# Attention on one core: the 1e-9 of the softmax denominator comes from a preset column that a reduction adds

## The diff under test

The sums in `sm` get a second column, which a fill sets to 1e-9 once at the start of VectorE's program. ScalarE writes its sums to the first column only. `den` is now a reduction (addition) over the two columns, where it was an addition of a constant, in the coarse units with a multiplication by 4. That factor is now a multiplication by 1/4 in the instruction that takes the coarse output from PSUM to `odT`, which was a copy.

```diff
-        sm = sb("sm", A, [P, 4, 4])
+        sm = sb("sm", A, [P, 4, 4, 2])
...
-                                              accum_out=sm[0:PQ, n % 4, h:h + 1])
+                                              accum_out=sm[0:PQ, n % 4, h, 0:1])
...
-                                              bias=nm[0:lq, n % 4, h:h + 1], accum_out=sm[0:lq, n % 4, h:h + 1])
+                                              bias=nm[0:lq, n % 4, h:h + 1], accum_out=sm[0:lq, n % 4, h, 0:1])
...
                 if u < NDS:
-                    link(dve.tensor_scalar(den[0:PQ, n % 2, 0:2], sm[0:PQ, n % 4, 0:2], 1e-9, float(POOLF), ALU.add, ALU.mult))
+                    link(dve.tensor_reduce(den[0:PQ, n % 2, 0:2], sm[0:PQ, n % 4, 0:2, :], AX.X, ALU.add))
...
-                    link(dve.tensor_scalar_add(den[0:lq, n % 2, :], sm[0:lq, n % 4, :], 1e-9))
+                    link(dve.tensor_reduce(den[0:lq, n % 2, :], sm[0:lq, n % 4, :, :], AX.X, ALU.add))
...
-                        last = dve.tensor_copy(odT[rows, hb % 2, pr, j * PQ:(j + 1) * PQ],
-                                               ps_o[n % 2][rows, h * PQ:(h + 1) * PQ])
+                        last = dve.tensor_scalar_mul(odT[rows, hb % 2, pr, j * PQ:(j + 1) * PQ],
+                                                     ps_o[n % 2][rows, h * PQ:(h + 1) * PQ], 1.0 / POOLF)
...
+            link(dve.memset(sm[:, :, :, :], 1e-9))
             for h in range(2):
                 off = slice((1 - h) * D, (2 - h) * D)
                 zero = dve.memset(kB[off, :, :, h, :], 0.0)
```

## What the kernel has to compute

```python
def _attn_ref(q, k, v):                    # q, k, v: (4, 8, 576, 64)
    B, H, S, D = q.shape
    factor = 4
    Sd = S // factor
    scale = 1.0 / np.sqrt(D)

    def sm_attn(qq, kk, vv):
        s = scale * np.matmul(qq, kk.transpose(0, 1, 3, 2))
        s = s - np.max(s, axis=-1, keepdims=True)
        a = np.exp(s)
        a = a / (np.sum(a, axis=-1, keepdims=True) + 1e-09)
        return np.matmul(a, vv)
    q_d, k_d, v_d = (x.reshape(B, H, Sd, factor, D).mean(axis=3) for x in (q, k, v))
    out_up = np.repeat(sm_attn(q_d, k_d, v_d), factor, axis=2)      # coarse part
    mask = np.abs(pos[:, None] - pos[None, :]) < factor              # local part
    scores = np.where(mask, scale * np.matmul(q, k.transpose(0, 1, 3, 2)), -1000000000.0)
    scores = scores - np.max(scores, axis=-1, keepdims=True)
    attn = np.exp(scores)
    attn = attn / (np.sum(attn, axis=-1, keepdims=True) + 1e-09)
    return (out_up + np.matmul(attn, v)).astype(np.float32)
...
```

## The kernel as it stood

| | |
|---|---|
| time, median of three runs | 925.32 us |
| profiled execution: time, span | 929.35 us, 927.7 us |
| mean granted TensorE clock | 0.98 |
| TensorE (PE) busy | 867.4 us, 93% |
| VectorE (DVE) busy | 451.3 us, 49% |
| ScalarE (ACT) busy | 348.8 us, 38% |
| GpSimd (POOL) busy | 232.9 us, 25% |
| of the 20 us from 160 to 180 us: PE, DVE, ACT, POOL busy | 16.21, 18.66, 15.01, 16.28 us |

### One profiled run, no edit

The page is one execution under the profiler, slowest core; times in us unless marked ns, Lnnn a source line. Parts: engine busy times, 40 slices in busy tenths (PEclk is TensorE's granted clock), DMA queues, the critical chain, the costliest instruction groups (busy, mean ns, idle before and its releaser), DMA issues.

```text
span 927.7 us, 13440 instructions
## 1 busy us (share of the span) xinstructions
PE 867.4 (93%) x4511; PEld 720.5 (78%) x4512; DVE 451.3 (49%) x892; ACT 348.8 (38%) x876; POOL 232.9 (25%) x355
## 2 busy tenths in 40 slices
PE   5889889789899999999999969999999999999998
PEld 4676666657478788888877857899999889999997
DVE  5896987978663543345563537312122353121211
ACT  4666675754253453435563524111111121111110
POOL 6886776774322122111222110000000000000000
PEclk9899999999599999999999998999999999999999
DMA  9658775640152843255553513002010020000000
GB/s 157 110 101 202 151 134 135 137 145 12 52 184 81 277 141 139 82 181 192 204 180 115 193 64 129 1 1 69 1 35 35 1 68 1 1 35 1 35 1 35
DMA packets 94128, 88.44 MB, mean 95 GB/s; under 512 B 63213, under 2 KB 68991, under 8 KB 94079
## 3 DMA queue, kind: packets, MB, share of 16 engines
q1 hardware_dynamic: 90203, 75.21, 29.6%
q0 software_dynamic: 3840, 12.59, 4.1%
q10 hardware_dynamic: 36, 0.01, 0.0%
HBM read 72.31 MB, written 15.48 MB: 95 GB/s over the span
## 4 chain that ended last, share of the span: by engine, by line
PE 72%; DVE 12%; DMA 4%; issue 4%; POOL 3%; ACT 2%; SPq 1%; ACTq 0%; DVEq 0%; POOLq 0%
PE bank L1646 16%; PE bank L1648 16%; PE bank L1647 16%; PE bank L1698 4%; PE bank L1699 4%; PE bank L1705 4%; DMA stage<-in_moe_w 2%; PE bank L1689 2%; DVE xT L1143 2%; DVE kB L1086 2%; DVE aT L1121 2%; PE bank L1476 1%; PE bank L1523 1%; DVE nm L1099 1%; PE bank L1570 1%
## 5 line engine op out<-in xcount | busy, mean ns | idle before, releaser
L1369 DVE SCALAR_TENSOR_TENSOR h2l<-bank,h2h 128x384 fp32r<-128x384 f32 x72 | 40.2, 559 | 190.0 <-ACT h2h L1022 190.0
L1022 ACT ACTIVATE h2h<-bank 128x384 fp32r<-128x384 f32 x72 | 35.4, 492 | 229.7 <-PE bank L1648 229.7
L1646 PE MATMUL bank<-uTh,W 128*128 128x384 f32 x288 | 98.1, 340 | 0.0
L1647 PE MATMUL bank<-uTl,W 128*128 128x384 f32 x288 | 97.5, 338 | 0.0
L1648 PE MATMUL bank<-uTh,W 128*128 128x384 f32 x288 | 97.1, 337 | 0.0
L1648 PE MATMUL bank<-W,h2l 128*128 128x512 f32 x216 | 84.5, 391 | 0.0
L1646 PE MATMUL bank<-W,h2h 128*128 128x512 f32 x216 | 84.3, 390 | 0.0
L1647 PE MATMUL bank<-W,h2h 128*128 128x512 f32 x216 | 84.1, 389 | 0.0
L1307 DVE TENSOR_TENSOR W<-stage,W 128x1024 fp32r<-128x1024 f32 x56 | 66.7, 1221 | 27.6 <-ACT W L968 27.3
L968 ACT ACTIVATE W<-stage 128x1024 fp32r<-128x1024 f32 x56 | 58.0, 1055 | 51.8 <-DVE ysb L1325 24.3
L1698 PE MATMUL bank<-W,hTh 128*128 128x512 f32 x184 | 76.3, 415 | 0.0
(11 more groups left out here) (223 smaller groups left out, 1815.4 us busy)
## 6 DMA issues: line engine op xcount, KB each, us to landing
stage<-in_moe_w SPq DMA_DIRECT2D x56, 512.0 KB, 5.9
vl<-in_v SPq DMA_DIRECT2D x40, 128.0 KB, 3.7
qraw<-in_q SPq DMA_DIRECT2D x32, 144.0 KB, 5.0
kraw<-in_k SPq DMA_DIRECT2D x32, 144.0 KB, 5.1
v<-in_v SPq DMA_DIRECT2D x8, 576.0 KB
ub<-y_dr SPq DMA_DIRECT2D x18, 256.0 KB, 3.9
out<-ob SPq DMA_DIRECT2D x18, 256.0 KB, 2.1
x_dr<-xrow SPq DMA_DIRECT2D x16, 256.0 KB, 3.0
```

The lines of the kernel that those rows point to most:

```text
L1022: act.activation(dst, bank[bk][:, 0:width], ACT.Relu).then_inc(relu_hi, 1)
L1369: dve.scalar_tensor_tensor(dst, bank[bk][:, 0:width], 0.0, hi.bitcast(F32), ALU.max, ALU.subtract).then_inc(bank_free, 1)
L1646: pe.matmul(ps, ah, bh, start=first, stop=False)
L1647: pe.matmul(ps, ah, bl, start=False, stop=False)
```

## Timing with the edit

Run time stayed within half a per cent, down by 0.25%.

The changed kernel takes 923.44 us (median of 18 runs) against 925.74 us for the kernel before on the same chips (18 runs). The ratio is 0.9975, 95% interval 0.9963 to 0.9986: faster by 0.14 to 0.37%, or 2.3 us by the medians, where 4.3 us had been forecast.

The account below looks back on a forecast made before the run. No engine was taken as full in the attention stage; VectorE delays on the chain mostly pass on. Of 5.4 us of waits 0.7 to 1.0 counted, less 0.3: about 4.3 us gained, 921.0 us, range 918.8 to 924.6.

Parts of the forecast that it names:

- The wait and its removal: Attention stage: the scalar add of 1e-9 waits for GpSimd to free the SBUF port, up to 1123 ns; a reduction takes about 0.17 us.
- The costs of the new form: One small fill ahead of the first unit and perhaps 10 ns per reduction, 0.5 us in all; output multiply unstretched.
- the strongest way to a slower kernel: Reduction still waits and the output multiply starts to wait, 64 at some 0.1 us: about 930 us; slower given 0.06.
- none of the engines is full: Attention stage, first 228 us: VectorE, ScalarE, TensorE and GpSimd take turns, so a VectorE delay is mostly passed on.
- 5.4 us of waits on the chain: Excess over the median of the denominator additions in eight places of the attention stage; 0.7 to 1.0 of it counted as gained.
- The stages behind only shift: Behind the attention stage: these stages only shift; no gain or loss of their own was counted.

## Review

### Why the direction was right and the size was not

In this part a "step" is the time from one of GpSimd's poolings of v to the next; the attention stage is the time from the first of them to VectorE's last addition of both parts.

The kernel gained 2.3 us where 4.3 us were forecast; its 923.44 us lie in the upper part of the stated range of 918.8 to 924.6 us.

**The wait and its removal: right.** The scalar add of 1e-9 on four values per row took up to 1123 ns because it waited for a GpSimd instruction to end. The reduction takes 163 ns at the longest beside the same GpSimd work. The local adds put back in scalar form, on the strided column, waited again for up to 1121 ns: it is the form of the instruction, not the place of its data. The Trainium skill, "VectorE: DVE Perf Modes", section "The perf-mode tier table", has fp32 `tensor_scalar` from SBUF in a faster mode and `tensor_reduce` in the plain one only; "SBUF — State Buffer" in the Trainium skill, section "SBUF: two separate sides", describes the port pair of VectorE and GpSimd as an exclusive lock that such a faster mode takes. The traces agree: the wait at 109.97 us ends at 111.09, GpSimd's instruction at 111.06.

**The costs of the new form: counted too high.** Half a microsecond was put down for the fill and 10 ns per reduction (72 of them alone would be 0.7 us), and the sum then took off 0.3. The fill takes 85 ns at 1.2 us, long before the first unit. The reductions are 13 to 14 ns shorter at the median than the scalar form (150 and 153 ns against 164 and 166). The multiplication by a quarter from PSUM takes 214 ns, as the copy did (215), so the strongest way to a slower kernel did not occur. The Trainium skill, "VectorE: DVE Perf Modes", section "Why PSUM operands drop a tier", has fp32 from PSUM in the plain mode only, with which this agrees.

**The step that failed: none of the engines is full, so that of 5.4 us of waits on the chain 0.7 to 1.0 would be gained.** The attention stage got 1.44 us shorter (1.56 in a second trace), about a quarter of the 5.4. The main cause of the outcome is that GpSimd was full beside VectorE where half of the waits lay. The three longest, 1.04 to 1.05 us each in the local units, fell in steps of 10.94 us in which GpSimd works for 9.61 us and has only the hand-overs between instructions free; they were 2.6 of the 5.4 us and worth nothing. The step that held the one at 57.09 us takes 10.94 us without it. With the reduction in the coarse units alone, these three waits all still there, the kernel took 923.27 us against 925.30: the whole gain. With the reduction in the local units alone it did not gain (ratio 1.0005, 0.9986 to 1.0024).

Of the five coarse waits the one at 68.24 us (0.66 us over the median) was worth 0.04 to 0.05 us, as VectorE then idles for TensorE. The other four, 2.1 us together, were worth 1.93 us with the coarse half alone and 1.06 us in the full change, where the collision and the clock told of below took the rest back. These 1.06 us and 0.4 us in other steps make the 1.44.

That GpSimd stood beside VectorE as a second limit was tested directly, by taking one instruction of 0.57 us per pair of heads from GpSimd. The step that takes 10.94 us in both kernels fell to 10.57 us with the scalar form and to 10.28 us with the reduction: GpSimd set its length, and the scalar form's wait came to the fore once GpSimd was relieved. The kernel before did not gain by the relief (ratio 1.0001), the changed kernel went from 923.4 to 920.3 us. Only part of this is the two limits hiding each other. In the traces the relief brought 2.44 us in the five steps that GpSimd fills with the scalar form and 3.16 us with the reduction. What else the kernel before gained it lost again in two steps where VectorE's subtraction of two SBUF tensors now met GpSimd's pooling of v (1.58 us instead of 0.68), one of them at a clock of 0.91; and of the 7.20 us by which the changed kernel's stage fell, 3.68 lie in two steps whose clock rose from 0.84 and 0.91 to 1.00.

**Missed altogether: freed time moves other work onto the port.** With both halves changed VectorE gets to the subtraction earlier, just ahead of GpSimd's pooling add of k, which then takes 0.77 us instead of 0.42, twice: two steps of 10.94 us become 11.3. With that subtraction one unit later they were 10.91 us again, which shows the cause. By itself the collision cost nothing more than where it stood before: at a clock of 1.00 this step and the next took 25.93 us together, and 25.97 us with the coarse half alone, where the subtraction meets the pooling of v in the next step. One unit later it cost more, 10.92 + 15.84 = 26.76 us at a clock of 1.00.

What the stage lost against the coarse half alone (209.87 and 208.13 us, 1.74 us) lies in two stretches with a lower granted clock. The step behind the second collision took 15.79 us at 0.91, where its twin two groups earlier took 14.64 us at 1.00: 1.15 us. The step from 41.78 us took 14.46 us at 0.84, and 13.59 us at 0.87 with the coarse half alone: 0.87 us. Gains of some 0.3 us in the rest stand against these 2.0 us. Whether the local half brings the lower clock is not shown. It came in four of six such steps in the three traces of the full change and of the local half alone, and in none of two with the coarse half alone; but also in one of two with the scalar form and GpSimd relieved, and in none of two with the full change and GpSimd relieved. The medians of the two kernels, 923.27 and 923.44 us, do not differ. That the clock caused the longer steps, and not only went with them, is read from the traces and was not isolated.

**The stages behind only shift: consistent.** The kernel gained 2.3 us by the medians, with an interval of 1.3 to 3.4 us, and the attention stage 1.4 to 1.6 us.

### What to carry to other kernels

A wait on the chain is worth its length only if no second engine is full beside it (three waits of 1.05 us here were worth nothing): look at the engine that takes the result up, and if it goes on to it without a pause, the wait is covered. Where two engines share a port, both a wait and its removal reorder who holds it; look for the next two-tensor instruction that will move into the freed time, and change one kind of unit at a time. Here half of the change brought as much as all of it (923.27 and 923.44 us), and both engines of a balanced pair had to be relieved together to bring 5 us. A trace is one execution: before a difference of a microsecond or two in it is believed, look at the granted clock of the same step in both traces and at how far each traced execution lies from its kernel's median.

### What the runs showed of the hardware that was not expected

- The port wait goes both ways. GpSimd's pooling add of k was stretched from 0.42 to 0.77 us by VectorE's subtraction, and the same subtraction from 0.68 to 1.58 us by GpSimd's pooling of v (1.27 us). "SBUF — State Buffer" in the Trainium skill, section "SBUF: two separate sides", lists VectorE instructions with two SBUF inputs among those that take the lock, and says that whichever engine starts first keeps it for the whole instruction; the order of starts in both cases agrees.
- The order of work repeated to some 0.02 us per step in both traces of the changed kernel, port collisions included, from 96 us on: 12.54, 11.29, 14.64 us in one trace of the changed kernel, 12.52, 11.31, 14.63 in the other. Even a dip of the granted clock repeated (0.91 and 0.89 in the step from some 173 us). Just inside it a window of 2 us stands at 0.50, the lower level of 1.2 GHz, after a window in which TensorE was busy for 0.61 us of 2:

```profile
117.00:119.00 2.00, 0.32 (x2) 0.00 (x0) 1.69 (x3) 1.18 (x4) 1.84 (x3) 1.00 0.00 0
119.00:121.00 2.00, 1.77 (x15) 1.59 (x16) 1.01 (x5) 0.57 (x3) 1.74 (x3) 1.00 0.00 0
...
168.00:170.00 2.00, 2.00 (x14) 1.66 (x13) 1.87 (x6) 1.75 (x7) 1.67 (x4) 1.00 0.00 1
170.00:172.00 2.00, 0.61 (x3) 0.22 (x2) 1.92 (x4) 1.49 (x5) 1.84 (x3) 1.00 0.00 0
172.00:174.00 2.00, 1.48 (x7) 1.16 (x8) 0.55 (x3) 0.01 (x1) 1.74 (x3) 0.70 0.00 0
174.00:176.00 2.00, 2.00 (x10) 1.94 (x9) 1.41 (x5) 1.99 (x6) 1.84 (x3) 0.50 0.00 0
```

These are windows of the kernel after: stretch, length, busy time of PE, PEld, DVE, ACT and POOL, clock, DMA share and GB/s. The first two rows are about the same place two groups earlier: TensorE was busy for 0.32 us of 2 there, and the clock stayed at 1.00. With the coarse half alone TensorE's pause at the later place is shorter (1.40 us busy in the window from 167 us, 1.32 in the one from 171), and the clock stays at 1.00 too. So the pause alone does not tell the two places apart, and what does is open.
